# Delta-rule solve on one core: the transposed inverse made by VectorE's 32x32 block transpositions

## The diff under test

- `w` holds only the even 32 columns of each head, both sides in one tile (128 x 8 x 32). The two masking passes of a level (64 partitions each) become one over 128 partitions, and the five clearings of the wide `w` are gone.
- TensorE's `level_z`, and VectorE's additions behind it, are gone. `z` is made by VectorE transposing `t` in blocks of 32x32, 128x512 elements at a time, after ScalarE has written `t`.
- The first `t` of a unit comes from VectorE's transposition of `z`, not from TensorE's transpositions and a copy by ScalarE.
- At level 4 the block that is off the diagonal has to move down 32 partitions as well. VectorE transposes it into `corner`, and TensorE moves it with two products (`move_z`), with two constant matrices that GpSimd makes at the start. ScalarE copies 128x256 elements out, as it did before.
- Two buffers of `n_high` take another place in memory.

The core of the diff:

```diff
-    w = copies("w", 1, [P, H, P], F16)
+    w = copies("w", NL, [P, H, C // 2], F16)
+    corner = m.sb("corner", [P, H, C // 2], F16)
+    lift, stay = m.sb("lift", [P, P], F16), m.sb("stay", [P, P], F16)
...
+            for a, down in ((lift, C // 2), (stay, 0)):
+                fill(a[:], 0.0)
+                for r in SIDES:
+                    at = r + C // 2 - down
+                    select(a[:, at:at + C // 2], ALU.not_equal, 1.0, -(r + C // 2), [[-1, C // 2]], 1)
... ScalarE: clear_w and first_t are gone
         def last_z(u):
-            act.wait_ge(z_prod[u % 2], levels_of(u, NL - 1))
-            copy(odd(z[u % ZS], NL - 1), odd_even(whole_(za[u % 2]), NL - 1)[:, :, :, 1, :]).then_inc(z_last, 1)
+            act.wait_ge(z_moved, u + 1)
+            copy(z[u % ZS][:, :, C // 2:C], moved(u)).then_inc(z_last, 1)
... VectorE
+        def first_t(u):
+            dve.wait_ge(z_first, u + 1)
+            need(dve, zl_prod, u - TS + 1)
+            nc.vector.transpose(flat(t[u % TS]), flat(z[u % ZS])).then_inc(t_first, 1)
-        def level_w(u, l, r):
+        def level_w(u, l):
...
-            tt(to, odd_even(whole_(ta[u % 2]), l)[r:r + C, :, :, 0, :], keep[r:r + C], ALU.mult).then_inc(w_ready[u % 2], 1)
+            tt(to, odd_even(whole_(ta[u % 2]), l)[:, :, :, 0, :], keep, ALU.mult).then_inc(w_ready[u % 2], 1)
         def level_z(u, l):
-            dve.wait_ge(z_prod[u % 2], levels_of(u, l))
-            to = odd(z[u % ZS], l)
-            tt(to, odd_even(whole_(za[u % 2]), l)[:, :, :, 1, :], to, ALU.add).then_inc(z_ready[u % 2], 1)
+            dve.wait_ge(t_ready[u % 2], levels_of(u, l))
+            nc.vector.transpose(flat(z[u % ZS]), flat(t[u % TS])).then_inc(z_ready[u % 2], 1)
+        def last_corner(u):
+            dve.wait_ge(t_ready[u % 2], levels_of(u, NL - 1))
+            need(dve, z_moved, u)
+            nc.vector.transpose(corner[:], t[u % TS][:, :, 0:C // 2]).then_inc(corner_made, 1)
... VectorE's body, its first part and its end
             if live(y):
-                level_w(y, 2, 0)
-                level_w(y, 2, C)
+                level_z(y, 1)
+                level_w(y, 2)
             if live(n):
+                last_corner(n)
                 r_full(n)
-            if live(y):
-                level_z(y, 1)
-            if live(n) and carries(n):
-                r_second(n)
-            if live(n):
+                if carries(n):
+                    r_second(n)
                 newton(n)
...
+            if live(f):
+                first_t(f)
... TensorE: first_t and level_z are gone
-                    last = mm(tile(ta[u % 2], r, h), z[u % ZS][r:r + C, h, :], w[l][r:r + C, h, r:r + C],
+                    last = mm(half_of(tile(ta[u % 2], r, h), l, 0), z[u % ZS][r:r + C, h, :], w[l][r:r + C, h, :],
                               start=False, stop=True, skip_group_check=True)
...
+        def move_z(u):
+            if u == 0:
+                pe.wait_ge(consts, 1)
+            pe.wait_ge(corner_made, u + 1)
+            need(pe, z_last, u - 1)
+            mm(moved(u), lift[:], corner[:], start=True, stop=False, skip_group_check=True)
+            mm(moved(u), stay[:], z[u % ZS][:, :, C // 2:C], start=False, stop=True, skip_group_check=True).then_inc(z_moved, 1)
... TensorE's body
             if live(n):
                 newton(n)
-                level_z(n, 4)
             if n == NU - 1:
                 values(1)
+            if live(n):
+                move_z(n)
```

More of the change, by code:

```diff
@@ L162, in attention @@
     kq = copies("kq", KQ - 2, [P, 2, HP, 2, P], F16)
-    w = copies("w", 1, [P, H, P], F16)
+    nh = copies("n_high", 2, [P, H, C], F16)
     kf, qf = copies("k_in", 2, [P, H, D]), copies("qT_in", 2, [P, HP, P])
@@ L173, in attention @@
     nd = copies("n_diag", NS_, [P, H, P], F16)
-    w += copies("w_more", NL - 1, [P, H, P], F16)
-    nh = copies("n_high", NS_, [P, H, C], F16)
+    w = copies("w", NL, [P, H, C // 2], F16)
+    nh += copies("n_high_more", NS_ - 2, [P, H, C], F16)
+    corner = m.sb("corner", [P, H, C // 2], F16)
+    lift, stay = m.sb("lift", [P, P], F16), m.sb("stay", [P, P], F16)
     kbp = copies("kb_pair", KB, [P, 2, H, C], F16)
@@ L219, in attention @@
     t_prod, t_ready = m.sems("t_prod"), m.sems("t_ready")
-    z_prod, z_ready = m.sems("z_prod"), m.sems("z_ready")
+    z_moved, z_ready = m.sem("z_moved"), m.sems("z_ready")
     z_last = m.sem("z_last")
@@ L229, in attention @@
     norm_in, beta_in = m.sems("norm_keys_in", len(GROUPS)), m.sem("beta_in")
-    w_cleared = m.sem("w_cleared")
+    t_first, corner_made = m.sem("t_first"), m.sem("corner_made")
     squared, summed, rooted = m.sem("norm_squared"), m.sem("norm_summed"), m.sem("norm_rooted")
@@ L250, in odd, with flat @@
         return odd_even(ap[:], l)[r, h, :, 1, :]
+    def flat(a):
+        return a[:].rearrange("p h c -> p (h c)")
     def half_of(a, l, e):
@@ L267, in slot, with moved @@
         return side[r:r + C, bank, n * P:n * P + (2 * D if wide else D)]
+    def moved(u):
+        return za[u % 2][:, 0:H * C // 2].rearrange("p (h c) -> p h c", c=C // 2)
     def turned(bank):
@@ L274, in levels_of @@
         return (u // 2) * NL + l + 1
-    def turns_of(u, l):
-        return (u // 2) * (NL + 1) + l + 2
     def adds_of(u, l):
@@ L473, in norm_roots @@
             nc.scalar.activation(root[:, norm_columns(i)], squares[:, norm_columns(i)], ACT.Sqrt, scale=0.25).then_inc(rooted, 1)
-        def clear_w(l):
-            a = w[l][:].rearrange("p h c -> p (h c)").bitcast(F32)
-            copy(a, zero.broadcast_to(list(a.shape))).then_inc(w_cleared, 1)
         def query(u):
@@ L502, in a_highs @@
             copy(ah[u % AS][:], na[u % 2][:, :, 1, :]).then_inc(a_high, 1)
[L504 to L507, removed]
         def turn(u, l):
-            act.wait_ge(t_prod[u % 2], turns_of(u, l))
+            act.wait_ge(t_prod[u % 2], levels_of(u, l))
             copy(even(t[u % TS], l), odd_even(whole_(ta[u % 2]), l)[:, :, :, 0, :]).then_inc(t_ready[u % 2], 1)
         def last_z(u):
-            act.wait_ge(z_prod[u % 2], levels_of(u, NL - 1))
-            copy(odd(z[u % ZS], NL - 1), odd_even(whole_(za[u % 2]), NL - 1)[:, :, :, 1, :]).then_inc(z_last, 1)
+            act.wait_ge(z_moved, u + 1)
+            copy(z[u % ZS][:, :, C // 2:C], moved(u)).then_inc(z_last, 1)
         def z_rests(u):
@@ L558, in scalar @@
         nc.scalar.activation(one_root, one_root, ACT.Sqrt)
-        clear_w(0)
-        clear_w(1)
         norm_squares(0)
-        clear_w(2)
         norm_roots(0)
-        clear_w(3)
-        clear_w(4)
         for j in bodies:
@@ L605, in scalar @@
                 n_diags(f, 0)
-                first_t(f)
             if g == 0:
@@ L670, in mask @@
                cast(masks[:].rearrange("p a c -> p (a c)"), 4), ALU.mult).then_inc(na_masked, 1)
-        def level_w(u, l, r):
+        def first_t(u):
[3 more added lines that the diff above has]
+        def level_w(u, l):
             dve.wait_ge(w_prod[u % 2], levels_of(u, l))
-            if u == 0 and l == 0:
-                dve.wait_ge(w_cleared, NL)
             keep = cast(lower[:, l, :], H).rearrange("p h (m s) -> p h m s", s=LEVELS[l])
-            to = odd_even(w[l][r:r + C, :, r:r + C], l)[:, :, :, 0, :]
-            tt(to, odd_even(whole_(ta[u % 2]), l)[r:r + C, :, :, 0, :], keep[r:r + C], ALU.mult).then_inc(w_ready[u % 2], 1)
+            to = w[l][:].rearrange("p h (m s) -> p h m s", s=LEVELS[l])
+            tt(to, odd_even(whole_(ta[u % 2]), l)[:, :, :, 0, :], keep, ALU.mult).then_inc(w_ready[u % 2], 1)
         def level_z(u, l):
-            dve.wait_ge(z_prod[u % 2], levels_of(u, l))
-            to = odd(z[u % ZS], l)
-            tt(to, odd_even(whole_(za[u % 2]), l)[:, :, :, 1, :], to, ALU.add).then_inc(z_ready[u % 2], 1)
+            dve.wait_ge(t_ready[u % 2], levels_of(u, l))
[4 more added lines that the diff above has]
+            nc.vector.transpose(corner[:], t[u % TS][:, :, 0:C // 2]).then_inc(corner_made, 1)
         def newton(u):
+            dve.wait_ge(corner_made, u + 1)
             dve.wait_ge(new_prod, u + 1)
@@ L752, in vector @@
             if live(y):
-                level_w(y, 2, 0)
-                level_w(y, 2, C)
+                level_z(y, 1)
+                level_w(y, 2)
             if live(n):
+                last_corner(n)
                 r_full(n)
-            if live(y):
-                level_z(y, 1)
-            if live(n) and carries(n):
-                r_second(n)
-            if live(n):
+                if carries(n):
+                    r_second(n)
                 newton(n)
             if live(x):
-                level_w(x, 0, 0)
-                level_w(x, 0, C)
+                level_w(x, 0)
             if x == 1:
@@ L777, in vector @@
             if live(y):
-                level_w(y, 3, 0)
                 level_z(y, 2)
-                level_w(y, 3, C)
+                level_w(y, 3)
             if y == 0:
@@ L792, in vector @@
```

(34 more changed lines are left out.)

## The computation

```python
k_n = k / (norm(k) + 1e-06)                 # B, H, S, D = 4, 8, 768, 48
for t in range(S):
    y[:, :, t] = q_t @ state
    v_old = state^T k_t
    state = state + b_t * outer(k_t, v_t - v_old)
x = y as (B, S, H*D)
# block 1: h = relu(x @ w_in); u, v = halves of h; v normalised over its channels
#          v_s = w_spatial @ v_n + b_spatial; x = (u * v_s) @ w_out
# block 2: theta = x @ w_theta; y = w_r @ (x cos theta) + w_i @ (x sin theta); u = x + y
#          out = u + relu(u @ w_ch)
```

## Where the time went without the edit

| | before |
|---|---|
| median of 3 runs | 878.7 us |
| the profiled execution | 883.29 us, its span 881.6 us |
| TensorE products busy | 823.5 us, 93% of the span |
| TensorE weight loads busy | 766.2 us, 87% |
| VectorE busy | 581.1 us, 66% |
| ScalarE busy | 437.6 us, 50% |
| GpSimd busy | 310.8 us, 35% |
| chain that ended last | PE 80%, DVE 7%, issue 6%, ACT 3%, POOL 3% |
| granted TensorE clock, mean | 0.975 |

### Profiler output for the unedited kernel

One profiled execution on the slowest core, in us unless ns is written; L12 is line 12 of the kernel. 1 busy time (PEld: TensorE's weight loads), 2 busy tenths in 40 slices (PEclk: granted clock), 3 DMA queues, 4 the chain that ended last, 5 costly groups with the idle time before them and its releaser, 6 DMA issues.

```text
span 881.6 us, 31481 instructions
## 1 busy us (share of the span) xinstructions
PE 823.5 (93%) x13728; PEld 766.2 (87%) x13728; DVE 581.1 (66%) x1116; ACT 437.6 (50%) x832; POOL 310.8 (35%) x366
## 2 busy tenths in 40 slices
PE   2798989898999899899999999999999999999998
PEld 1677878787888788779999999999998999999997
DVE  6887989878889888757616426336455844736534
ACT  5776767767767676447124124234344433334331
POOL 7785758776758572204100000000022121121220
PEclk9899999989999998899999999999999999999999
DMA  8113121112121100301000000001410000100101
GB/s 298 57 44 123 35 64 44 54 33 64 34 64 47 52 25 23 119 7 51 1 0 1 1 1 0 0 0 64 170 38 0 21 35 1 54 1 1 54 1 55
DMA packets 21682, 38.28 MB, mean 43 GB/s; under 512 B 1840, under 2 KB 15664, under 8 KB 21552
## 3 DMA queue, kind: packets, MB, share of 16 engines
q1 hardware_dynamic: 21552, 36.35, 12.4%
HBM read 31.56 MB, written 4.72 MB: 41 GB/s over the span
## 4 chain that ended last, share of the span: by engine, by line
PE 80%; DVE 7%; issue 6%; ACT 3%; POOL 3%; DMA 1%; SPq 0%; DVEq 0%; ACTq 0%; POOLq 0%
PE dense_ps L1105 16%; PE dense_ps L1107 16%; PE dense_ps L1106 16%; PE t_ps L876 4%; PE front_ps L840 4%; PE z_ps L885 4%; PE t_ps L863 3%; PE front_ps L827 2%; PE side_ps L943 2%; PE side_ps L985 2%; PE t_ps L872 1%; PE extra_ps L997 1%; PE t_ps L852 1%; PE side_ps L968 1%; PE side_ps L952 1%
## 5 line engine op out<-in xcount | busy, mean ns | idle before, releaser
L1306 POOL TENSOR_TENSOR vn_f<-vn_f 128x384 f32<-128x384 f32 x24 | 24.5, 1020 | 390.0 <-ACT vn_f L1351 390.0
L1105 PE MATMUL dense_ps<-w_spatial_pair,vn_pair 128*128 128x384 f32 x336 | 112.3, 334 | 0.0
L1107 PE MATMUL dense_ps<-w_spatial_pair,vn_pair 128*128 128x384 f32 x336 | 112.3, 334 | 0.0
L1106 PE MATMUL dense_ps<-w_spatial_pair,vn_pair 128*128 128x384 f32 x336 | 112.2, 334 | 0.0
L678 DVE TENSOR_TENSOR w_more<-t_ps,ident_band_lower 64x256 f16<-64x256 f32 x192 | 80.3, 418 | 20.8 <-PE t_ps L863 17.6
L465 ACT ACTIVATE t<-t_ps 128x512 f16<-128x512 f16 (+1 forms) x144 | 59.8, 416 | 33.1 <-PE t_ps L876 31.1
L1544 DVE TENSOR_TENSOR vn_pair<-vn_f,vn_pair 128x384 fp32r<-128x384 f32 x48 | 31.7, 662 | 58.6 <-ACT vn_pair L1313 58.6
L1105 PEld LDWEIGHTS dense_ps<-w_spatial_pair,vn_pair 128*128 128x128 f32 x336 | 63.1, 188 | 0.1
L1106 PEld LDWEIGHTS dense_ps<-w_spatial_pair,vn_pair 128*128 128x128 f32 x336 | 63.1, 188 | 0.0
L1107 PEld LDWEIGHTS dense_ps<-w_spatial_pair,vn_pair 128*128 128x128 f32 x336 | 63.1, 188 | 0.0
L1480 DVE BATCH_NORM_STATS2 stats<-v_u_f 128x6 f32<-128x512 f32 x24 | 16.7, 694 | 62.6 <-ACT v_u_f L1371 62.4
(11 more groups left out here) (225 smaller groups left out, 2616.5 us busy)
## 6 DMA issues: line engine op xcount, KB each, us to landing
qT_in<-in_q SPq DMA_DIRECT2D x24, 256.0 KB, 3.6
k_in<-in_k SPq DMA_DIRECT2D x24, 192.0 KB, 3.3
v_in<-in_v SPq DMA_DIRECT2D x24, 192.0 KB, 2.4
outT<-g_f SPq DMA_DIRECT2D x6, 576.0 KB, 3.2
w_spatial_f<-in_w_spT SPq DMA_DIRECT2D x3, 768.0 KB, 7.4
w_in_f<-in_k SPq DMA_DIRECT2D x3, 576.0 KB, 7.9
x_f<-in_k SPq DMA_DIRECT2D x3, 576.0 KB, 10.1
w_in_f<-in_w_in SPq DMA_DIRECT2D x1, 1536.0 KB, 7.6
```

The source lines that it names most:

```text
L1105: mm(out, lhs(LO), rhs(HI), start=first, stop=False)
L1106: mm(out, lhs(HI), rhs(LO), start=False, stop=False)
L1107: return mm(out, lhs(HI), rhs(HI), start=False, stop=last)
L1306: tt(ta[:, r], ta[:, r], xt[:, r], ALU.mult).then_inc(zr_full, 1)
```

## Expected

TensorE, slightly fuller than VectorE, was to fall to 10.9 us a unit, leaving VectorE the bound at 12.9; 0.85 us of idle time won, times 24 units, about 20 us: 879 to 859 us, range 844 to 877.

## Measured

Faster: a run takes 1.1% less time than it did.

The kernel after takes 873.7 us (median of 14 runs), the kernel before 881.87 us (14 runs). The ratio is 0.9889, with a 95% interval of 0.9857 to 0.9921: faster by 1.1%, some 10 us. Timed again later beside the experiments, it came out at 0.9839 (0.9789 to 0.9888). The two intervals overlap; the forecast ratio of 0.977 lies outside both.

What follows compares the result with a forecast made beforehand.

Steps and rivals of the forecast that it cites:

- the direction: Whole kernel: faster, 879 to 859 us; chance of faster by over 0.5% was 0.80.
- TensorE's work as what binds before: Attention units before: TensorE about 92% busy, 13.2 us a unit, a little fuller than VectorE at 89%, 12.9 us.
- the price of the transposition: VectorE in attention units: each of five 128x512 transpositions taken at 0.68 us, from another pass of 512 columns.
- The small one: VectorE in attention units: the one 128x256 transposition, taken at 0.42 us.
- The rival: VectorE's 512-column transposition at 1.04 us: 14.7 us a unit, kernel about 888 us; slower by over 0.5%, chance 0.11.
- VectorE's other passes: VectorE in attention units: ten passes of 0.418 and four of 0.417 us go, five of 0.418 come.
- the size of TensorE's saving: TensorE in attention units: 2.1 us of z products and 0.44 of transpositions go, 0.25 comes; net about 2.3 us.
- The two new products of 256 columns: TensorE in attention units: two added products, estimated at 0.25 us a unit together.
- VectorE as the next bound, whose idle time could be won: Attention units: of VectorE's 1.5 us idle a unit, mostly waiting for TensorE's level product, 0.85 us is won.
- VectorE becomes the bound: Attention units: VectorE loses 5.85 us, gains 5.9, stays at 12.9 us, while TensorE falls to 10.9 us.

## Review

### Why the prediction was wrong

**The outcome and its main cause.** The forecast was 859 us, or 2.3% less; the kernel got 1.1% faster (873.7 us; 1.6% when it was timed again). The gain comes from the products that TensorE no longer makes. With those for z cut from eight to one a level in the old kernel, and nothing else changed, the ratio was 0.983, and a unit at full clock fell from 14.16 to 13.55 us; the whole change brings it to 13.47. With idle products put into the new kernel at the old places, so that TensorE was as busy as before (13.11 us a unit against 13.09), the gain was gone (1.003, 14.52 us a unit). The shortfall has two parts, taken up below: a unit at full clock lost 0.6 to 0.7 us and not 0.85, which is 4 to 6 us in the kernel, and the new kernel spent more time at the lower clock, which is 3 to 7 us by the estimate below.

**Right: the direction, and TensorE's work as what binds before.** VectorE's wait for TensorE's level product fell from 9.5 to 1.2 us in 190 us.

**Right: the price of the transposition.** It was taken at 0.68 us, from another pass of 512 columns, since no row showed one; it measured 0.69 us. The small one took 0.42 to 0.45 us, estimated at 0.42. The rival, a transposition at 1.04 us and a slower kernel, did not come. From 32 columns (0.191 us) to 512 (0.691 us) it grows by 1.04 ns a column. VectorE's other passes came out too: the rows of what the change took out and put in are 5.85 us a unit each. The Trainium skill's "Vector Engine (DVE) Microarchitecture Reference", section "The reshape front-end and per-opcode configuration", says that the transposing front end is made to "sustain one element per cycle per lane". A constant cost per column fits the runs: the line through these two sizes gives 0.424 us at 256 columns, where the new kernel measured 0.422.

**Wrong: the size of TensorE's saving.** The prediction took 52 ns for each of the 40 products, their busy time over their count, and got 2.3 us a unit net. TensorE's busy time at full clock fell by 1.23 us (13.09 to 11.86), a figure good to some 0.4 us: moving the corner's products alone, with nothing taken out, raised it to 12.30 and 12.15. The 195 ns of a row are the latency of one product, and the row's 52 ns hold the end of the last product of each group, which can overlap products of other lines. The chain of waits is nearer: there eight products for z took 0.23 or 0.34 us, 29 to 43 ns each. Even that is high: with 35 of the 40 taken out, and one of 256 columns, TensorE's busy time fell by 0.74 us, at most 21 ns each. The two new products of 256 columns, estimated at 0.25 us without a row, took 0.28 and 0.11 us in the chain. The change also halves the columns of the sixteen products a level that add to `t`. The prediction left this out, and rightly, as it came out: sixteen took 0.37 us before and 0.35 after. For a single product of 64 columns the Trainium skill ("TensorE: Matmul & The Clock Gate", section "Single matmul latency") gives (398 + columns) / 2.4, by which I estimate 193 ns; the trace's 195 agrees. Its section "Back-to-back issue gap" tells that figure apart from the spacing that sets throughput, and the chain's 29 to 43 ns agrees that the spacing is far smaller.

**Wrong: VectorE as the next bound, whose idle time could be won.** VectorE was to stay at 12.9 us a unit, and 0.85 of its 1.5 us of idle time was to go. The prediction called most of that idle time a wait for TensorE's level product. The trace of the old kernel has 25.2 us of idle time on VectorE between 100 and 290 us, and 9.5 of it, or 0.73 us a unit, was that wait; another 10.6 us were waits for ScalarE in the serial part. With the change the first fell to 1.2 us and the waits in the serial part grew to 22.6. At full clock VectorE's idle time went from 1.59 to 1.35 us a unit: 0.24 was won, where 0.85 was forecast. The other 0.45 us of the shorter unit came from its busy time, 12.57 to 12.12, though its rows add up to the same; busy time counts passes that overlap once. The step "VectorE becomes the bound" fell with a run that took 1.4 us a unit off it: the unit took 13.44 us instead of 13.47, and VectorE waited longer for ScalarE and TensorE in the serial part. It is luck that the two errors, the idle time and the busy time, partly cancelled. At full clock a unit fell by 0.69 us in one execution and 0.61 in another, where 0.85 was forecast.

**Missing: the clock.** The prediction read its windows where the granted clock was 1.00, and left the clock out of the sum. In 19 executions of the new kernel its mean is 0.967, in 46 of the old one 0.982. TensorE runs at two levels, 1.2 and 2.4 GHz, so that 2 x (1 - clock) x span is the time at the lower one: 57 and 31 us. A straight line through each set of executions gives 859.8 and 877.1 us at no such time, with 0.21 and 0.27 us lost for each microsecond at the lower level. That is 17.3 us of gain at full clock, of which 3.5 us (11.8 less 8.3) are given back. With the slope of either kernel on the 26 us of difference it would be 5 to 7 us. The two sets ran in part on different chips, so this is an estimate; the executions of one chip alone (6 and 17) give 859.1 and 876.8 us.

**What is not settled.** Two things. First, why the new kernel gets the lower clock. It is not simply TensorE's busy time: with 24 idle products a unit ahead of its new wait, the clock was 0.964; with 48 spread over six places, 0.978. The new wait for the corner is not shown to be it either: the new kernel without that wait has 0.972, against 0.969 beside it, and the 24 idle products filled most of it. The old kernel with the wait written in had 0.982, but TensorE hardly stood there (0.5 us in 250 against 16.0), so it tests nothing. Second, what holds the unit at about 13.4 us once TensorE has less to do. Moving the wait for the corner left it at 13.45 and 13.30 us, a shorter VectorE pass in the serial part at 13.34, and less transposition work at 13.44. Such a mean is good to 0.1 or 0.2 us. No one of them sets the unit alone; that a mixture does is not shown.

### What to carry to other kernels

Price products that are taken out of a dense stream at no more than their spacing in the chain of waits, not by a group's busy time over its count: here that was 29 to 43 ns against 52, a run without most of them saved 21, and half of the forecast saving was not there. An engine that is 90% busy is not therefore the next bound: add up what ends its idle time, row by row, before counting on it. Here only 9.5 of 25 us were the wait that the change removes, and the waits in the serial part grew. Compare units at the same granted clock, and ask what the change does to the clock, since time saved on TensorE may be partly given back there. When a wait is added to test it, look in the trace whether the engine stands there: here it did not.

### What the runs showed of the hardware

- VectorE's masking pass took no longer for 128 partitions than for 64 (0.39 us for 128 x 256 elements, written densely, 0.418 us for 64 x 256, written with gaps), so one pass over both halves took the place of two.
- A transposition of 32x32 blocks, f16 from the on-chip buffer and back to it, took 0.191 us for 32 columns, 0.42 to 0.45 for 256 and 0.691 for 512.
- Sixteen 64x64 products took 0.37 us in the chain with 64 columns each and 0.35 us with 32: halving the columns saved next to nothing.
- Dips of the clock came in every kernel, though TensorE was busy for 88 to 92% of a unit at full clock. A unit wholly at the lower level took 16.7 us, against 13.5 at full clock; in the straight line above, a microsecond at the lower level cost only 0.2 to 0.3 us.
- Mean clocks differed between kernels of like TensorE work: 0.964 (12.84 us of TensorE time a unit) and 0.978 (13.11 us). What the difference hangs on was not found.
